# Attention on one core: the last step's product placed ahead of this step's transposes in TensorE's program

### What is the reference?

```python
scores = scale * np.matmul(q, k.transpose(0, 1, 3, 2))
psi_rel = np.log1p(np.abs(rel))
psi_i = np.log1p(np.maximum(pos[:, None].astype(np.float32), 1.0))
h = np.maximum((psi_rel / psi_i)[..., None] @ w1 + b1, 0.0)
bias = h @ w2
scores = scores + bias.transpose(2, 0, 1)[None, :, :, :]
scores = scores - np.max(scores, axis=-1, keepdims=True)
attn = np.exp(scores)
attn = attn / (np.sum(attn, axis=-1, keepdims=True) + 1e-09)
out = np.matmul(attn, v).astype(np.float32)
...
h = np.maximum(np.maximum(x @ w1, x @ w2), x @ w3)
x = (h @ w_out).astype(np.float32)
gate = 1.0 / (1.0 + np.exp(-(x @ w_gate)))
out = (gate * (x @ w_val) @ w_out2).astype(np.float32)
```

### What was edited?

In each step TensorE's program now has the product of the last step ahead of the transposes of this step (and so ahead of the second bias tile). The waits in the functions are the same, no instruction is added or removed, and the other engines' programs are untouched.

```diff
                 scores(s + LEAD)
             if s in bias_steps:
                 made.sum(pe, FIRST + 2 * s)
+            if s:
+                product(s - 1)
             turn_tile(s)
             if s in bias_steps:
                 made.sum(pe, FIRST + 2 * s + 1)
-            if s:
-                product(s - 1)
         product(NS - 1)
```

### What does the profiler show before the change?

The page is one execution under the profiler, slowest core; times in us unless marked ns, Lnnn a source line. Parts: engine busy times, 40 slices in busy tenths (PEclk is TensorE's granted clock), DMA queues, the critical chain, the costliest instruction groups (busy, mean ns, idle before and its releaser), DMA issues.

```text
span 1016.9 us, 21853 instructions
## 1 busy us (share of the span) xinstructions
PE 974.1 (96%) x8662; PEld 880.1 (87%) x8662; DVE 708.8 (70%) x1636; ACT 439.3 (43%) x1030; POOL 226.8 (22%) x349
## 2 busy tenths in 40 slices
PE   5689999999998999999999999999999999999998
PEld 2355888888878999999999999999999999788887
DVE  7798667776778996887956848787878778522110
ACT  6488777877785211111225652324232234322210
POOL 0123466445459121201010041112111110000000
PEclk9799999999999999999999999999999999999999
DMA  5665564545123022031152311312313117624320
GB/s 180 215 204 159 146 238 140 156 130 161 34 72 106 1 79 78 22 114 64 43 177 76 101 42 68 109 71 66 115 45 112 47 48 242 224 95 154 100 97 31
DMA packets 78453, 110.95 MB, mean 109 GB/s; under 512 B 7440, under 2 KB 49040, under 8 KB 78352
## 3 DMA queue, kind: packets, MB, share of 16 engines
q1 hardware_dynamic: 78352, 109.56, 33.6%
HBM read 67.97 MB, written 41.56 MB: 108 GB/s over the span
## 4 chain that ended last, share of the span: by engine, by line
PE 86%; DVE 8%; issue 2%; DMA 2%; ACT 2%; POOL 1%; SPq 0%; DVEq 0%; POOLq 0%; ACTq 0%
PE bank L1605 44%; PE bank L1641 14%; PE at_score L654 9%; PE bank L1624 7%; PE at_out L673 5%; DVE at_prob L487 4%; PE at_bias_acc L251 2%; ACT bias_out L228 1%; PE pb_acc L251 1%; PE at_turn_lower L622 1%; DMA scratch_bias<-bias_out 1%; PE at_turn_upper L622 1%; DVE t_lo L858 1%; DVE pb_unit L210 1%; DVE u_r L1302 0%
## 5 line engine op out<-in xcount | busy, mean ns | idle before, releaser
L1605 PE MATMUL bank<-t_hi,u_hi 128*128 128x288 f32 x1176 | 346.4, 295 | 4.2 <-DVE u_v L1278 3.1
L1605 PE MATMUL bank<-t_hi,u_lo 128*128 128x288 f32 x1176 | 346.9, 295 | 0.0
L1605 PE MATMUL bank<-t_lo,u_hi 128*128 128x288 f32 x1176 | 346.6, 295 | 0.0
L1605 PEld LDWEIGHTS bank<-t_hi,u_hi 128*128 128x128 f32 x1176 | 220.9, 188 | 5.7 <-DVE u_v L1278 3.8
L1605 PEld LDWEIGHTS bank<-t_lo,u_hi 128*128 128x128 f32 x1176 | 221.1, 188 | 0.0
L1605 PEld LDWEIGHTS bank<-t_hi,u_lo 128*128 128x128 f32 x1176 | 221.0, 188 | 0.0
L1461 ACT COPY u_p<-bank 128x288 f32<-128x288 f32 x84 | 33.1, 394 | 262.6 <-PE bank L1605 262.6
L487 DVE CUSTOM_DVE_ANT_0 at_prob<-at_score,ai_bias 128x576 f32<-128x576 f32 x128 | 91.7, 754 | 44.1 <-PE at_score L654 42.4
L654 PE MATMUL at_score<-ai_qkv 64*128 64x64 f32 (+1 forms) x640 | 109.5, 457 | 11.3 <-DVE at_low L487 9.3
L460 POOL TENSOR_SCALAR at_prob<-at_prob,at_rinv 128x576 f32<-128x576 f32 x128 | 93.8, 746 | 89.2 <-DVE at_rinv L495 89.2
L654 PEld LDWEIGHTS at_score<-ai_qkv 64*128 64x128 f32 x640 | 72.7, 189 | 39.8 <-issue 19.2
(11 more groups left out here) (104 smaller groups left out, 1661.5 us busy)
## 6 DMA issues: line engine op xcount, KB each, us to landing
ai_qkv<-in_qkv SPq DMA_DIRECT2D x16, 928.0 KB, 6.5
scratch_g<-u_r SPq DMA_DIRECT2D x24, 576.0 KB, 2.9
g_raw<-scratch_g SPq DMA_DIRECT2D x8, 1536.0 KB, 6.8
scratch_bias<-bias_out SPq DMA_DIRECT2D x36, 295.5 KB, 3.4
scratch_h<-u_r SPq DMA_DIRECT2D x12, 576.0 KB, 2.9
h_raw<-scratch_h SPq DMA_DIRECT2D x8, 864.0 KB, 4.8
ai_bias<-scratch_bias SPq DMA_DIRECT2D x16, 288.0 KB, 2.8
u_raw<-in_moe_w SPq DMA_DIRECT2D x36, 128.0 KB, 3.0
```

Of the source, the lines that this page charges most:

```text
L1605: last = nc.tensor.matmul(to, w[:, weight, kt], t[c][:, act, kt], start=(kt == 0 and s == 0), stop=(kt == 1 and s == 2))
```

### How long did it take before?

| what | value |
| --- | --- |
| time, median of 3 runs | 1019.66 us (1018.41 to 1021.0) |
| time of the profiled execution | 1018.65 us |
| its span | 1016.9 us |
| TensorE matmuls busy | 974.1 us (96% of the span) |
| VectorE busy | 708.8 us (70%) |
| ScalarE busy | 439.3 us (43%) |
| GpSimd busy | 226.8 us (22%) |
| TensorE busy from 120 to 180 us | 57.46 of 60 us |
| VectorE busy from 120 to 180 us | 43.95 of 60 us |
| ScalarE busy from 120 to 180 us | 46.98 of 60 us |
| granted TensorE clock from 60 us on to 380 us | 1.00 of full speed |

### What was predicted before the run?

It took TensorE as the limit from about 107 us to the attention's end, at about 3.1 us a step. 1019.7 + 2 (steady steps) - 0.4 (bias steps) = 1021.3, rounded down for absorption to 1021.0 us, range 1018.0 to 1024.5.

### Faster or slower?

Change in run time: +0.57%.

| what | before | changed |
| --- | --- | --- |
| time, median | 1020.17 us (6 runs, 1018.41 to 1021.0) | 1025.89 us (6 runs, 1023.79 to 1027.95) |
| ratio to before | | 1.0057, 95% interval 1.0042 to 1.0072 |
| time of the profiled execution | 1018.65 us | 1027.95 us |
| its span | 1016.9 us | 1026.2 us |

The change makes the kernel 5.7 us slower, and the interval of the ratio lies wholly above 1. I had predicted 1021.0 us, range 1018.0 to 1024.5 us; the measured time lies above the range.

A forecast was written before the change was run, and what follows sets the result against it.

The forecast's parts named there:

- the mechanism of the loss in the steady steps: Steady attention steps: copies end about 1.1 us after the transposes, within 1.3 us of scores, except beside a preparation piece.
- 0.2 us to spare: Plain steady step: margin left when copies released about 1.1 us after the transposes fit in 1.3 us of scores.
- a piece on ScalarE delays the copies by 0.2 to 0.4 us: Steady steps with a ScalarE preparation piece: copies come 0.2 to 0.4 us later, within 2 us lost for both engines.
- a piece of 0.8 us on VectorE pushes the next bias pass by about 0.25 us: Steady steps with a VectorE piece: its copy starts 0.3 us later, delaying the bias pass; part of the 2 us.
- off TensorE's path: End of attention: last product waits bare about 1 us, but the first layer then waits for GpSimd's sums; nothing counted.
- the bias steps give little: Eleven bias steps: product and transposes cover TensorE's waits, but VectorE has no idle time; 0.4 us gained.
- these 3.5 us: Eleven bias steps: TensorE's waits for ScalarE's emptying of the shared bank, 0.5 us a step, 3.5 us in all.
- The strongest way to the other side: Bias steps paced by TensorE: 3.5 us of waits return, steady steps lose nothing, 1016.2 us; faster by over 0.3%: chance 0.12.

### Why was the prediction wrong, and where it was right?

I predicted 1021.0 us; the kernel took 1025.89 us, against 1020.17 before. My sum had 2 us lost in the steady steps of the attention, 0.4 us won in the steps that make the bias tiles, and nothing for the tail (the last steps, behind the last scores). By stretches of the traces it was 5.1 us lost, 0.7 us won and 2.0 us lost.

**The main cause.** Before, the product was the last thing in TensorE's step, so ScalarE's copy of the previous product (`out`, one bank) could stand behind a preparation piece for the first feed-forward layer without harm. The new order makes the product start right after the scores, about 1.3 us after the transposes, and in seven of the thirteen steps with a piece on ScalarE its 0.5 to 0.8 us then hold up TensorE: 4.3 us in all. With the new order in the steady steps alone the kernel took 1024.81 us (1.005 of before); with the new order everywhere but the copy of `out` put ahead of the piece it took 1021.34 us instead of 1025.89. The tail is the second cause (below): with the copy ahead of the piece and TensorE's order of before in the last three steps the kernel took 1020.41 us, against 1020.47 before.

**Right: the mechanism of the loss in the steady steps.** I said that in a plain step the copies would end about 1.1 us after the transposes, inside 1.3 us of scores, and that a piece on ScalarE no longer fits. Both hold, the second for seven of thirteen pieces: in a plain step the product follows the scores without a wait. But the "0.2 us to spare" were not there: the copy of `out` ended 0.17 us before the product began, and 0.14 us passes between the end of that copy and a product that waits for it.

**Wrong in size, the step that failed: "a piece on ScalarE delays the copies by 0.2 to 0.4 us", 2 us in all.** The seven steps delayed by a piece lost 0.55 to 0.84 us each, and the steady steps 5.1 us. The estimate timed the piece as work ahead of the next step's copies, where part of it would fall into ScalarE's idle time (1.23 us ahead of the copies in a plain step). In ScalarE's program the piece stands behind the copies of its own step's transposes and ahead of the copy of `out`: it begins only once the transposes are copied, so that no idle time takes it up, and with nearly nothing to spare it comes through in full (a piece with 0.52 us on the chain costs 0.55 us, one with 0.81 us costs 0.84 us). The prediction had named the wait for the copy of `out`, and timed it only for the step without a piece. The Trainium skill, page "PSUM — Partial Sum Buffer", section "Engine vs sequencer instructions", says that the queues of ScalarE, VectorE and GpSimd are strictly first in, first out. The traces agree: ScalarE ran the 0.63 us piece ahead of the copy of `out`, though the product to be copied had ended more than 1 us before.

**Wrong: "a piece of 0.8 us on VectorE pushes the next bias pass by about 0.25 us".** Pieces of up to 0.82 us cost nothing that shows; one of 0.94 us goes with a growth of 0.15 us and one of 1.06 us with 0.23 us. In a plain step VectorE's next bias pass still had a wait of 0.45 us for the scores.

**Wrong: the tail is "off TensorE's path".** With the new order in the last three steps alone the kernel took 1022.17 against 1019.99 us. Once there are no scores left, nothing covers the copies: the changed kernel waits 1.06, 1.11, 1.68 and 1.10 us ahead of its last four products. In the kernel before, TensorE's waits there come to 2.1 us. I had counted one such wait, not four, and had taken the layer's start as set by GpSimd's sums. The layer's first matmul stands behind the last product in TensorE's own program, so it came 3.4 us later counted from the last scores. Of this, 1.6 us were won back where TensorE waits within the layer (its idle time there fell from 4.2 to 2.6 us), and 2.0 us were left at the end.

**Right in direction: the bias steps give little.** I counted 0.4 us, since VectorE has no idle time there. From 64 to 96 us TensorE's wait for ScalarE (3.5 us) went, and 2.2 us of waiting for VectorE came. I had read these 3.5 us as the waits of all eleven steps; they are those of seven, and all eleven waits are 6.5 us. The bias steps themselves became 1.5 us shorter, more than I counted; 0.8 us of it went again where VectorE waits for the load of the last bias, whose last tile is now emptied 1.0 us later (counted from the start of the scores of step 13); I had not looked at that tile. This link is read from the traces and was not tested by itself. That so little was left in the end is thus partly luck. With the new order in the bias steps alone the kernel took 1018.87 against 1019.99 us, ratio 0.9991 (0.9975 to 1.0006), and the stretch with that load in it was 0.9 us shorter in the trace. The strongest way to the other side, that TensorE paces these steps and its waits come back in full, did not happen.

**A remainder.** With the copy of `out` moved ahead, the steady steps still took 1.5 us more than before over 62 steps. About 0.6 us of it stand at three steps where VectorE has a piece of 0.92 to 1.06 us. The rest comes by 0.05 or 0.06 us in other steps (a plain step takes 3.13 us against 3.08). It fits the rows below on the weight load of the transposes, but that these waits cause it was not tested.

The three parts measured alone are -1.1, +4.8 and +2.2 us by the medians, in sum +5.9 us beside 5.7 us for the whole change.

### What carries over to other kernels?

When a consumer is moved earlier in one engine's program, look up every semaphore that it waits for, find the instruction that sets it, and read what stands ahead of that instruction in its own engine's program, in the steps with side work as well as in the plain one. A step that just fits has no room for a side piece of 0.6 us, but the piece can be put behind the release, which here gave back most of the loss; count the way from release to start (0.14 us here) before calling time spare. Treat the end of a software pipeline apart: cover that comes from later steps' work is gone there.

### What did the runs show of the hardware that I had not expected?

Transposes that follow a product wait for their first weight load. Waits of the weight loads from 120 to 300 us (total us, times, longest) in the changed kernel:

```profile
PEld at_turn_lower L622 <- issue: 7.4, 43, 0.2
```

That is 0.17 us each, where the kernel before, whose transposes follow the scores, had 2.0 us in 12. In the changed kernel's chain the first transpose takes 0.20 us after a product and the others 0.06 us.

The start differs between kernels whose first stage is the same: the scores of step 5 began between 50.09 and 53.55 us. TensorE's granted clock by stretches of 5 us in the changed kernel (the column after POOL's):

```profile
30.00:35.00 5.00, 1.33 (x11) 0.89 (x8) 2.79 (x8) 2.35 (x6) 0.00 (x0) 0.92 1.01 399
35.00:40.00 5.00, 3.93 (x16) 1.79 (x16) 2.19 (x6) 2.93 (x7) 1.14 (x2) 0.50 0.70 207
40.00:45.00 5.00, 3.10 (x14) 1.79 (x16) 3.34 (x10) 0.00 (x0) 1.10 (x3) 0.50 0.40 129
45.00:50.00 5.00, 4.52 (x31) 1.94 (x25) 3.90 (x11) 3.26 (x7) 0.19 (x1) 0.50 0.24 64
50.00:55.00 5.00, 4.98 (x57) 2.56 (x55) 4.56 (x14) 2.85 (x7) 0.94 (x2) 0.87 0.34 83
```

It fell to 0.50 (1.2 of 2.4 GHz) after TensorE had been busy 1.33 of 5 us, and was back only after 50 us. In the kernel before it was at full speed again from 44 us on, in the kernel with the new order in the steady steps alone from 40 us on. The later it was back, the later the scores of step 5 began: 50.09, 51.22 and 54.05 us in these three. That the clock is the reason was not tested. Of the two profiled spans' difference of 9.3 us, 2.8 us lie before these scores.
